# Root factors of the first 768 tokens by logarithm, exponential and one Newton step

**Profile.** The page is one execution under the profiler, slowest core; times in us unless marked ns, Lnnn a source line. Parts: engine busy times, 40 slices in busy tenths (PEclk is TensorE's granted clock), DMA queues, the critical chain, the costliest instruction groups (busy, mean ns, idle before and its releaser), DMA issues.

```text
span 1043.8 us, 18064 instructions
## 1 busy us (share of the span) xinstructions
PE 1001.8 (96%) x6084; PEld 914.8 (88%) x6084; DVE 759.7 (73%) x1537; ACT 548.0 (53%) x1161; POOL 574.3 (55%) x560
## 2 busy tenths in 40 slices
PE   5999878999999999999999999999999999999998
PEld 4776656777999999999999999999889998899887
DVE  6778766776878877797768676689665977579643
ACT  5677756766554355543544444555454554455432
POOL 7965666893888306885038870289103990069300
PEclk9999988999999999999999999999999999999999
DMA  8444423330222212212212122122213222141122
GB/s 249 118 129 138 127 80 109 115 97 22 64 79 65 78 46 77 81 61 82 62 61 82 62 82 70 52 81 73 70 61 121 82 72 64 48 142 61 51 61 91
DMA packets 48099, 87.75 MB, mean 84 GB/s; under 512 B 5166, under 2 KB 14382, under 8 KB 48010
## 3 DMA queue, kind: packets, MB, share of 16 engines
q1 hardware_dynamic: 48010, 86.60, 26.2%
HBM read 77.28 MB, written 4.87 MB: 79 GB/s over the span
## 4 chain that ended last, share of the span: by engine, by line
PE 82%; DVE 3%; issue 1%; ACT 1%; POOL 0%; DVEq 0%; ACTq 0%
PE BK L1076 25%; PE BK L1075 25%; PE BK L1077 25%; PE OP L1044 2%; PE TP L1028 2%; PE SC L1013 1%; DVE PR L767 1%; DVE X L800 1%; PE SC L1014 1%; DVE PT L789 1%; PE BK L1131 0%; ACT PR L531 0%; POOL X L427 0%; ACT L531 0%; ACT L563 0%
## 5 line engine op out<-in xcount | busy, mean ns | idle before, releaser
L1075 PE MATMUL BK<-XC,WU 128*128 128x384 f32 x840 | 281.7, 335 | 0.1
L1077 PE MATMUL BK<-XC,WU 128*128 128x384 f32 x840 | 280.7, 334 | 0.0
L1076 PE MATMUL BK<-XC,WU 128*128 128x384 f32 x840 | 280.6, 334 | 0.0
L397 POOL TENSOR_TENSOR ST<-ST 128x256 f32<-128x256 f32 x60 | 62.8, 1047 | 297.1 <-DMA ST<-in_w_up 296.7
L859 DVE TENSOR_TENSOR WU<-ST,WU 128x512 fp32r<-128x512 f32 x177 | 179.8, 1020 | 0.0
L1075 PEld LDWEIGHTS BK<-XC,WU 128*128 128x128 f32 x840 | 157.7, 188 | 1.2 <-issue 0.6
L1076 PEld LDWEIGHTS BK<-XC,WU 128*128 128x128 f32 x840 | 157.7, 188 | 0.3
L1077 PEld LDWEIGHTS BK<-XC,WU 128*128 128x128 f32 x840 | 157.7, 188 | 0.0
L663 ACT ACTIVATE WD<-WR 128x512 fp32r<-128x512 f32 x84 | 53.0, 631 | 168.9 <-PE BK L1077 168.9
L907 DVE TENSOR_TENSOR WD<-WR,WD 128x512 fp32r<-128x512 f32 x84 | 60.5, 721 | 104.6 <-ACT WD L663 104.6
L607 ACT ACTIVATE WU<-ST 128x512 fp32r<-128x512 f32 x177 | 116.4, 695 | 0.0
(11 more groups left out here) (111 smaller groups left out, 1972.1 us busy)
## 6 DMA issues: line engine op xcount, KB each, us to landing
ST<-in_w_up SPq DMA_DIRECT2D x120, 256.0 KB, 2.8
WR<-in_w_down SPq DMA_DIRECT2D x84, 256.0 KB, 2.6
Kraw<-in_kT SPq DMA_DIRECT2D x16, 576.0 KB, 4.3
Qraw<-in_qT SPq DMA_DIRECT2D x16, 576.0 KB, 6.0
out_rows<-HF SPq DMA_DIRECT2D x18, 256.0 KB, 2.1
QO<-QA SPq DMA_DIRECT2D x15, 288.0 KB, 6.5
Vt<-in_v SPq DMA_DIRECT2D x16, 256.0 KB, 2.9
Vt<-in_v SPq DMA_DIRECT2D x16, 32.0 KB, 2.0
```

What stands on the lines that cost most here:

```text
L397: pool.tensor_tensor(raw[:, 3], raw[:, 6], raw[:, 5], ALU.add).then_inc(s_done, 1)
L1075: pe.matmul(dst, w(0), x(0), start=start, stop=False, skip_group_check=skip_group_check)
L1076: pe.matmul(dst, w(0), x(1), start=False, stop=False, skip_group_check=skip_group_check)
L1077: return pe.matmul(dst, w(1), x(0), start=False, stop=stop, skip_group_check=skip_group_check)
```

**Timings so far.**

- median of 3 runs: 1045.77 us
- profiled execution: its time / its span: 1045.63 us / 1043.8 us
- TensorE busy (matmuls): 1001.8 us, 96%
- VectorE / ScalarE / GpSimd busy: 73% / 53% / 55%
- mean granted TensorE clock: 0.992
- 20 to 75 us: TensorE / VectorE / ScalarE / GpSimd busy: 51.4 / 40.9 / 37.4 / 45.1 us of 55
- 130 to 185 us: the same, granted clock 0.88: 44.7 / 38.0 / 33.6 / 36.1 us of 55
- addition of two 128x384 squares on VectorE, median: 587 ns
- reciprocal of 128x96 on VectorE, median: 743 ns

**Computes.**

```python
def _moe_ref(x, w_gate, w_val, w_out, rms_g):
    rms = np.sqrt(np.mean(x * x, axis=-1, keepdims=True) + 1e-06)
    xn = x / rms * rms_g
    g = xn @ w_gate
    silu = g * (1.0 / (1.0 + np.exp(-g)))
    val = xn @ w_val
    return (silu * val @ w_out)
# attention: scores = scale * q @ k^T + min(bias, 0), causal; softmax; @ v
# second layer: h = x @ w_in; (h - tanh(h)) @ w_out
```

**Patch.** The root factor of a chunk is made as exp(-0.5 ln(m)), with m the mean square plus 1e-6, and one Newton step follows: with g the guess, the factor is (m g g - 3) g, and the missing -0.5 goes into the gain. A table set that holds the logarithm and the exponential is loaded at the start of ScalarE's program. Each chunk has its own pair of buffers in SQ. The squares, additions, mean and root of each chunk are placed at other steps, and GpSimd's gain and norm of the first chunk and its first two splits stand one pair earlier.

```diff
-SQ_STEPS, MS_STEP, ROOT_STEP = ((5, 6, 7, 10), (1, 2, 5, 6)), (14, 8), (15, 10)
-RINV = 4
+SQ_AT = (7, 16, STEPS + 1, STEPS + 6)
+ADD_AT = (None, 17, STEPS + 2, STEPS + 7)
+MS_AT, LOG_AT, EXP_AT, NEWTON_AT = STEPS + 9, STEPS + 11, STEPS + 11, (STEPS + 12, STEPS + 16, STEPS + 16)
+def root_events(at, b, n):
+    return [(c, t) for c in (0, 1) for t, when in enumerate(at) if when == (b - c) * STEPS + n]
-        SQ = sb("SQ", [P, 2, CH], F32)
+        SQ = sb("SQ", [P, 2, 2, CH], F32)
@@ GpSimd
-                    pool.tensor_scalar(x, x, gcol[:, t:t + 1], 1.0, ALU.mult, ALU.mult).then_inc(xg_done, 1)
+                    pool.tensor_scalar(x, x, gcol[:, t:t + 1], -0.5, ALU.mult, ALU.mult).then_inc(xg_done, 1)
-                pool.wait_ge(rinv_done, RINV * (c + 1))
+                pool.wait_ge(newton, 3 * (c + 1))
+                if b == 1 and p == 2:
+                    gain(0)
                 if b == 1 and p == 3:
-                    gain(0)
+                    norm(0)
                 if b == 2:
                     if p == 0:
-                        norm(0)
+                        first_split(0)
                     if p == 1:
-                        first_split(0)
+                        first_split(1)
                     if p == 2:
-                        first_split(1)
                         gain(1)
@@ ScalarE
             def square(c, t):
+                act.wait_ge(o_evac, c * (STEPS + QB * t + 2) + (1 - c) * (QB * t + 4))
                 if t >= 2:
                     act.wait_ge(sq_sum, c * (KT - 1) + t - 1)
-                    act.nop(nofuse=True)
-                act.activation(SQ[:, min(t, 1)], X[:, t, bass.ds(c * CH, CH)], ACT.Square).then_inc(sq_done, 1)
-            def root(c):
+                act.nop(nofuse=True)
+                act.activation(SQ[:, c, min(t, 1)], X[:, t, bass.ds(c * CH, CH)], ACT.Square).then_inc(sq_done, 1)
+            def log(c):
                 act.wait_ge(ms_read, c + 1)
-                act.activation(SQ[:, 0], SQ[:, 0], ACT.Sqrt, bias=eps[:, 0:1]).then_inc(rms_done, 1)
+                act.activation(SQ[:, c, 0], SQ[:, c, 1], ACT.Ln).then_inc(log_done, 1)
+            def guess(c):
+                act.wait_ge(log_done, c + 1)
+                act.activation(SQ[:, c, 0], SQ[:, c, 0], ACT.Exp, scale=-0.5).then_inc(guess_done, 1)
-                            if c:
-                                act.wait_ge(xn_done, KT)
+            act.preload_act_table_set("natural_log_exp_and_others")
@@ VectorE
-            def rinv(c, i):
-                cols = slice(i * CH // RINV, (i + 1) * CH // RINV)
-                dve.wait_ge(rms_done, c + 1)
-                dve.reciprocal(SQ[:, 0, cols], SQ[:, 0, cols]).then_inc(rinv_done, 1)
+            def read_mean(c):
+                dve.wait_ge(ms_done, c + 1)
+                dve.tensor_scalar(SQ[:, c, 1], MS, RMS_EPS, None, ALU.add).then_inc(ms_read, 1)
+            def improve(c, i):
+                guess, mean = SQ[:, c, 0], SQ[:, c, 1]
+                if i == 0:
+                    dve.wait_ge(guess_done, c + 1)
+                else:
+                    dve.wait_ge(newton, 3 * c + i)
+                if i < 2:
+                    dve.tensor_tensor(mean, mean, guess, ALU.mult).then_inc(newton, 1)
+                else:
+                    dve.scalar_tensor_tensor(guess, mean, 3.0, guess, ALU.subtract, ALU.mult).then_inc(newton, 1)
@@ TensorE, in batch
                     scores(b, n, 0)
-                    if c in (0, 1) and n == MS_STEP[c]:
-                        pe.wait_ge(o_evac, b * STEPS + n - V_LAG - 1)
-                        mean_square(c)
                     ...
                     scores(b, n, 1)
-                    if c in (0, 1) and n == MS_STEP[c]:
-                        pe.wait_ge(ms_read, c + 1)
                     if n >= T_LAG or not first:
                         transposes(b, n - T_LAG, 1)
+                    for c, _ in root_events((MS_AT + 1,), b, n):
+                        pe.wait_ge(ms_read, c + 1)
                     if n >= V_LAG or not first:
                         values(b, n - V_LAG)
+                    for c, _ in root_events((MS_AT,), b, n):
+                        pe.wait_ge(onesm_set, 2)
+                        pe.wait_ge(o_evac, b * STEPS + n - V_LAG)
+                        mean_square(c)
```

More of the change, by code:

```diff
@@ L234, in build @@
         sq_done = sem("sq_done"); sq_sum = sem("sq_sum"); ms_done = sem("ms_done"); ms_read = sem("ms_read")
-        rms_done = sem("rms_done"); rinv_done = sem("rinv_done"); xn_done = sem("xn_done"); xg_done = sem("xg_done")
+        log_done = sem("log_done"); guess_done = sem("guess_done"); newton = sem("newton"); xn_done = sem("xn_done"); xg_done = sem("xg_done")
         sqw_done = sem("sqw_done"); sqw_sum = sem("sqw_sum"); msw_done = sem("msw_done")
@@ L426, in norm @@
                     x = X[:, t, c * CH:(c + 1) * CH]
-                    pool.tensor_tensor(x, x, SQ[:, 0], ALU.mult).then_inc(xn_done, 1)
+                    pool.tensor_tensor(x, x, SQ[:, c, 0], ALU.mult).then_inc(xn_done, 1)
             def first_split(j):
@@ L554, in square @@
             def square(c, t):
+                act.wait_ge(o_evac, c * (STEPS + QB * t + 2) + (1 - c) * (QB * t + 4))
                 if t >= 2:
                     act.wait_ge(sq_sum, c * (KT - 1) + t - 1)
-                    act.nop(nofuse=True)
-                act.activation(SQ[:, min(t, 1)], X[:, t, bass.ds(c * CH, CH)], ACT.Square).then_inc(sq_done, 1)
-            def root(c):
+                act.nop(nofuse=True)
+                act.activation(SQ[:, c, min(t, 1)], X[:, t, bass.ds(c * CH, CH)], ACT.Square).then_inc(sq_done, 1)
+            def log(c):
                 act.wait_ge(ms_read, c + 1)
-                act.activation(SQ[:, 0], SQ[:, 0], ACT.Sqrt, bias=eps[:, 0:1]).then_inc(rms_done, 1)
+                act.activation(SQ[:, c, 0], SQ[:, c, 1], ACT.Ln).then_inc(log_done, 1)
+            def guess(c):
+                act.wait_ge(log_done, c + 1)
+                act.activation(SQ[:, c, 0], SQ[:, c, 0], ACT.Exp, scale=-0.5).then_inc(guess_done, 1)
             def batch(b, first=False, last=False):
                 for n in range(STEPS):
-                    c = b - 1
-                    if c in (0, 1) and n == ROOT_STEP[c]:
-                        root(c)
                     for hh in range(2):
@@ L575, in batch @@
                             pad(b, n - 1)
[L577 to L580, removed]
-                            if c:
-                                act.wait_ge(xn_done, KT)
-                        square(c, SQ_STEPS[c].index(n))
+                    for c, t in root_events(SQ_AT, b, n):
+                        square(c, t)
+                    for c, _ in root_events((LOG_AT,), b, n):
+                        log(c)
+                    for c, _ in root_events((EXP_AT,), b, n):
+                        guess(c)
+            act.preload_act_table_set("natural_log_exp_and_others")
             act.wait_ge(qk_in[0], 2 * 16)
@@ L805, in add_square @@
                 dve.wait_ge(sq_done, c * KT + t + 1)
-                dve.tensor_tensor(SQ[:, 0], SQ[:, 0], SQ[:, 1], ALU.add).then_inc(sq_sum, 1)
-            def rinv(c, i):
-                cols = slice(i * CH // RINV, (i + 1) * CH // RINV)
-                dve.wait_ge(rms_done, c + 1)
-                dve.reciprocal(SQ[:, 0, cols], SQ[:, 0, cols]).then_inc(rinv_done, 1)
+                dve.tensor_tensor(SQ[:, c, 0], SQ[:, c, 0], SQ[:, c, 1], ALU.add).then_inc(sq_sum, 1)
+            def read_mean(c):
[11 more added lines that the diff above has]
+                    dve.scalar_tensor_tensor(guess, mean, 3.0, guess, ALU.subtract, ALU.mult).then_inc(newton, 1)
             def batch(b, first=False, last=False):
@@ L824, in batch @@
                             evacuate(b, n - T_LAG, hh)
[L825 to L834, removed]
+                        if hh == 0:
+                            for c, _ in root_events((MS_AT + 1,), b, n):
+                                read_mean(c)
+                    for c, t in root_events(ADD_AT, b, n):
+                        add_square(c, t)
+                    for c, i in root_events(NEWTON_AT, b, n):
+                        improve(c, i)
             for hh in range(2):
@@ L1050, in mean_square @@
                 pe.wait_ge(sq_sum, (c + 1) * (KT - 1))
-                pe.matmul(MS, onesm[:], SQ[:, 0], start=True, stop=True).then_inc(ms_done, 1)
+                pe.matmul(MS, onesm[:], SQ[:, c, 0], start=True, stop=True).then_inc(ms_done, 1)
             def batch(b, first=False, last=False):
```

**Predicted.** Attention was taken as bound by a ring of TensorE, VectorE and ScalarE. Of 20 us lost there, 5 were left for new work and a dip, 15 come back: 1045.8 - 15 = 1030.8 us; predicted 1031, range 1027 to 1039.

**Outcome.** The edit saved 1.3% of the run time.

The changed kernel takes 1031.53 us, the median of 4 runs (1031.22 to 1031.94); the kernel before, in the same comparison, 1045.92 us (1043.49 to 1046.42). The ratio is 0.9867, with a 95% interval of 0.9851 to 0.9883: 14.4 us less. The profiled executions span 1030.2 us after and 1043.8 us before, 13.6 us apart.

A forecast was written before the change was run, and what follows sets the result against it.

The forecast's parts named there:

- Attention lost 20 us on its root work: Six pairs of heads, 90.91 to 192.64 us, take 101.73 us; at 13.6 us each they would take 81.6.
- The wait of 5.6 us for the shared buffer: Second chunk's squares wait 5.6 us for GpSimd to scale the first; TensorE is busy 1.95 us of 4.
- The four table loads, with TensorE idle behind them: The two square roots bring four loads of 1.283 us each, 5.1 us on ScalarE, with TensorE idle behind.
- The dips of the clock should explain most of the rest: After each stall TensorE runs near its lower clock, 0.57 in one stretch; this explains most of the remaining loss.
- Three passes of VectorE at the price of an addition: Per chunk, three full-width passes on VectorE take 1.8 us, replacing four reciprocals of 0.743 us, 3.0 us.
- 5 us for new work and one dip that may survive: Of attention's 20 us lost, 5 stay for added work, the mean's trip to VectorE and one clock dip.
- The way to the other side: In attention the logarithm needs another table, loads, stalls and dips stay, a second function adds: 1047 us; slower 0.02.

**Why the prediction was right.**

The prediction was 1031 us, 14.8 us less than before; the kernel takes 1031.53 us, 14.4 less than the 1045.92 us measured beside it.

The main cause of the gain is that two kinds of stall of ScalarE are gone, which made TensorE stand still and then run at the lower of its two clocks: the four table loads around the two square roots, and the wait of the second chunk's squares for a buffer that GpSimd was still reading. With own buffers for each chunk alone the kernel took 1041.42 us, 4.9 less than the kernel before; with logarithm, exponential and Newton step alone, and so without the four loads, 1037.56 us, 8.8 less; with both parts and every square, mean and root at its old step 1033.37 us, 13.0 less. That is nine tenths of the measured gain without any change of placement.

That the forecast came out within 0.4 us of the gain is in part luck. Of the 20 us that it put down to the stalls and their dips, 4.7 lay in pairs of heads that had no stall; the 5 us that it set aside for something else, the new work and one dip, were about as much. And 1.8 us came from the new steps, to which it gave nothing.

Point by point:

- **Attention lost 20 us on its root work, readable from the distance between GpSimd's preparations of the pairs.** The place is right: six pairs of heads took 101.7 us, the change brought them to 87.7, and the whole gain is there. That the two causes and their dips made up all of the 20 us is not: 15.4 us lay in the three pairs with a root or the wait for the buffer, and 4.7 in the other three, which had neither. The first three gave back 12.9 us, the others 1.1.
- **The wait of 5.6 us for the shared buffer.** Right that it costs: own buffers alone took the pair that holds it from 19.3 to 14.4 us and the kernel down by 4.9 us. This includes the dip of the clock behind the wait: with the clock held up by added matmuls and the wait left in, the pair took 17.3 us. So some 2 us of the 4.9 were the clock's and some 3 the wait's, less than the 5.6 us that ScalarE stood still and that the prediction counted before any dip.
- **The four table loads, with TensorE idle behind them.** Right for this kernel, where they stood: between the kernels at the old steps with and without them lie 8.0 us (1041.42 and 1033.37), more than the 5.1 us that they last. This includes some 10 us at the lower clock behind the second root, and the reciprocals against the new passes. But no such price belongs to a load as such. Put back into the changed kernel at its own steps, the same four loads cost 2.8 us by the medians (1034.31 us; the intervals overlap, and a dip of the clock that did not follow them is part of it); three steps later, right before the block of 64 tokens, 8.9 us (1040.41). What differs in the traces is what TensorE has queued: scores of 320 keys, transposes and 20 value products in the one case, and so little in the other that it stood still for 2.98 us.
- **The dips of the clock should explain most of the rest.** The rest was 20 less 5.6 and 5.1, some 9 us. The mechanism is shown: with matmuls added to the kernel before, just ahead of its three stalls, the granted clock stayed at 1.00 and the kernel took 1040.44 us against 1045.22, although it did more work. The size was overstated: 4.8 us, with an interval of 3.4 to 7.6 from the ratio, about half of that rest. The waits were overstated too, 10.7 us against some 6.4 that the three pairs with a stall lost to them with the clock held up. The remainder lay elsewhere: 4.7 us in the pairs without a stall and some 3 in the others, which stay when the stalls are gone. By the Trainium skill ("TensorE: Matmul & The Clock Gate", "What's actually happening") the clock follows how busy TensorE has been; the traces agree, since the filled stalls kept it at 1.00 and the same stalls unfilled led to stretches at 0.50 to 0.58.
- **Three passes of VectorE at the price of an addition, 1.8 us a chunk, instead of 3.0 us of reciprocals.** This term was mis-sized: in the changed kernel the passes of the first chunk took 0.63, 0.96 and 1.65 us, 3.2 in all, a little more than the reciprocals. The passes are not slow in themselves; they ran beside GpSimd, as the last section shows. What this cost the kernel no run measured; the 5 us left for all of the new work covered it.
- **5 us for new work and one dip that may survive.** The six pairs still take 6.1 us more than six undisturbed ones, and no dip survived. But this is not the price of the new work: 3.6 of them lie in the three pairs that had no stall before and lost 4.7 us there already, and the squares, additions and means of the old kernel are still in it. The term met its number in part because it stood for old losses that the prediction had put down to the stalls. How much the new work costs stays open. In the changed kernel TensorE waits 2.0 us, 1.0 per chunk, for VectorE's copy of the mean.
- **The way to the other side, a logarithm that needs another table.** Did not come: one load at the start serves all of attention. By the Trainium skill ("ScalarE: Activation LUTs", "Table sets: the hidden batching unit") one set holds both functions, and the trace agrees: one load of 1.283 us at the start, and none between the 160 exponentials and two logarithms of attention.
- **The new steps.** The prediction gave them no gain of their own. They are worth some 1.8 us: 1033.37 us at the old steps, 1031.53 at the new; the intervals of the ratios overlap, but in the profiles one pair shows it each time. It takes 16.5 to 16.6 us in all five kernels with the old steps and 14.9 to 15.0 in all three with the new. TensorE stood 1.5 us there for an addition of squares that ran 2.1 us beside GpSimd; with the mean a step later it no longer waits, though the addition is as long. The prediction did not see this.

**What to carry to other kernels.**

Where several engines work in a ring, measure the period of the ring in a disturbed and in an undisturbed stretch: the difference is the most that can be won, and it holds the effects that follow a stall as well as the stall. Here 14 of 20 us came back. Take the loss of each period apart before it is put down to a cause: periods without the stall had lost 4.7 us too. Price a table load, or any pause of ScalarE, by what TensorE has queued at that step, not by its duration; if it can't be removed, try it where TensorE has most queued (here 6.1 us between two places three steps apart). When a stall can't be removed either, a few matmuls without use ahead of it may pay for themselves through the clock, as 30 of them did here with 4.8 us.

**What the runs showed of the hardware.**

**A stall of 2 us of TensorE can cost twice, through its clock.** In the kernel before TensorE was busy for 2.0 to 2.5 us of a 4 us stretch at each stall, and then ran at 1.2 GHz for some 3.4 to 6.8 us, worked out from the granted clock of the stretches behind. Whether the clock fell was not the same for like stalls: behind the first root it fell in the kernel before and stayed up with own buffers alone (pairs of 17.6 and 16.6 us). It also fell without a long stall: with the loads put back, in a stretch in which TensorE waited 0.9 us at the longest (0.90, then 0.67); in the changed kernel it waited as long at the same place and the clock stayed at 1.00.

**VectorE's operations with two inputs in SBUF took two to four times as long where they ran beside GpSimd's.** VectorE's last Newton pass of the changed kernel, and GpSimd's work at that time, from the two timelines:

```profile
112.92 0.96 DVE L831 TENSOR_TENSOR SQ<-SQ 128x384 f32<-128x384 f32 x1
...
113.54 1.61 POOL L394 TENSOR_TENSOR QA<-Qraw,QA 64x576 fp32r<-64x576 f32 x1
...
113.91 1.65 DVE L833 SCALAR_TENSOR_TENSOR SQ<-SQ 128x384 f32<-128x384 f32 x1
```

And the same pass with both parts at the old steps, where it ran between GpSimd's operations, and an addition beside GpSimd's split:

```profile
118.62 0.55 DVE L818 SCALAR_TENSOR_TENSOR SQ<-SQ 128x384 f32<-128x384 f32 x1
...
143.45 1.81 POOL L435 TENSOR_TENSOR XC<-X,XC 128x768 fp32r<-128x768 f32 x1
143.77 1.91 DVE L807 TENSOR_TENSOR SQ<-SQ 128x384 f32<-128x384 f32 x1
```

The pass takes 0.55 us alone and 1.65 us beside GpSimd. In both cases VectorE ends 0.4 us after GpSimd's operation does (115.56 against 115.15, 145.68 against 145.26), a little less than its own time alone: it looks held until GpSimd is through, and not slowed evenly. By the Trainium skill ("SBUF — State Buffer", "Who interferes with whom") a VectorE instruction with two SBUF inputs contends with a GpSimd instruction that reads SBUF, for a port pair that is locked exclusively; these rows agree. No run moved the Newton passes by themselves, so what their length costs the kernel is open.

**A table switch took its load and little more.** In the kernel with the loads put back the first load starts 0.02 us after ScalarE's last read ends, and from there to the logarithm, with both loads and the root of one column, 2.79 us pass. The Trainium skill ("ScalarE: Activation LUTs", "What ACT_TABLE_LOAD costs") has about 2.66 us for every switch, of which 1.283 us are the load; two would be 5.3 us. The load's duration agrees, the rest does not show here, where ScalarE had been busy right up to the load, and the measurement decides.
